# Attention phases in a linear-attention and two-MoE kernel: three one-chunk TensorE products become one strided product

### What does this kernel compute?

```python
mag = np.sqrt(a_re * a_re + a_im * a_im)
scale = np.minimum(mag, 0.999) / (mag + 1e-06)
a_re_n, a_im_n = (a_re * scale, a_im * scale)
for t in range(S):
    new_re = ar * S_re - ai * S_im
    new_im = ar * S_im + ai * S_re
    S_re, S_im = (new_re + kv, new_im)
    y[:, :, t] = np.einsum('bhd,bhde->bhe', q[:, :, t], S_re)
...
a = x @ w_a; b = x @ w_b; x = a * b @ w_out          # 3072 x 384, 1536 wide
...
out[mask] = gate_w[mask, None] * (np.maximum(xe @ w1[e], 0.0) @ w2[e])   # 8 experts, 1024 wide
```

### What was edited?

In `phases`, the three products that add chunk 0 to chunk 1, chunk 2 to chunk 3 and chunk 4 to chunk 5 become one. It reads chunks 0, 2 and 4 and writes chunks 1, 3 and 5, each chunk being 48 columns in a row. It stands where the first of the three stood. The two products with the pair sums stay; the second of them is now the last and raises `turned`.

```diff
-                pe.matmul(out[:, 1:2], ones, S[:, h, 0:1], start=False, stop=False)
+                pe.matmul(out[:, 1:NC:2], ones, S[:, h, 0:NC - 1:2], start=False, stop=False)
                 pe.matmul(out[:, 2:6], ones, pt[:, h, 0:1].to_broadcast([P, 4, DH]), start=False, stop=False)
-                pe.matmul(out[:, 3:4], ones, S[:, h, 2:3], start=False, stop=False)
-                pe.matmul(out[:, 4:6], ones, pt[:, h, 1:2].to_broadcast([P, 2, DH]), start=False, stop=False)
-                pe.matmul(out[:, 5:6], ones, S[:, h, 4:5], start=False, stop=True).then_inc(s["turned"], 1)
+                pe.matmul(out[:, 4:6], ones, pt[:, h, 1:2].to_broadcast([P, 2, DH]), start=False, stop=True).then_inc(s["turned"], 1)
```

### What did one profiled run look like?

One profiled execution on the slowest core, in us unless ns is written; L12 is line 12 of the kernel. 1 busy time (PEld: TensorE's weight loads), 2 busy tenths in 40 slices (PEclk: granted clock), 3 DMA queues, 4 the chain that ended last, 5 costly groups with the idle time before them and its releaser, 6 DMA issues.

```text
span 1316.2 us, 29321 instructions
## 1 busy us (share of the span) xinstructions
PE 1250.4 (95%) x12322; PEld 1093.8 (83%) x12322; DVE 709.1 (54%) x1032; ACT 657.8 (50%) x1236; POOL 177.5 (13%) x163
## 2 busy tenths in 40 slices
PE   6899999999999998999999999999999999999996
PEld 5888888888888888888888888888887899999996
DVE  5899999999999988411112111121123533334442
ACT  8888888888888756122222222212122444334442
POOL 1000000000000000121231422314134111111111
PEclk9999999999999999999999999999999999999998
DMA  7125556555556326400020010000003333344343
GB/s 138 38 56 152 157 161 192 181 180 154 152 157 168 121 75 229 144 0 24 1 49 1 15 34 1 24 1 25 1 7 90 86 116 119 137 139 136 136 141 117
DMA packets 198691, 126.87 MB, mean 96 GB/s; under 512 B 159388, under 2 KB 178627, under 8 KB 198576
## 3 DMA queue, kind: packets, MB, share of 16 engines
q1 hardware_dynamic: 192656, 115.43, 30.0%
q0 software_dynamic: 4352, 9.47, 2.0%
q10 hardware_dynamic: 1568, 0.30, 0.1%
HBM read 73.04 MB, written 53.70 MB: 96 GB/s over the span
## 4 chain that ended last, share of the span: by engine, by line
PE 58%; issue 1%; POOL 0%; DMA 0%; DVE 0%; POOLq 0%; ACT 0%; ACTq 0%
PE m_a L1533 12%; PE m_x L1547 11%; PE m_b L1533 11%; PE e_y L1683 10%; PE e_h L1671 10%; PE m_tr L1568 1%; PE e_tr L1641 1%; PE m_tr L1554 0%; PE m_tr L1561 0%; PE m_x L1646 0%; PE m_a L1578 0%; DMA xs_scratch<-x2s,pos 0%; DMA xe<-xs_scratch 0%; POOL xs_scratch L1328 0%; POOL out L1363 0%
## 5 line engine op out<-in xcount | busy, mean ns | idle before, releaser
L1440 DVE TENSOR_TENSOR pr<-asb,m_b 128x512 f32<-128x512 f32 x72 | 49.5, 688 | 338.0 <-ACT asb L1252 338.0
L1252 ACT COPY asb<-m_a 128x512 f32<-128x512 f32 x72 | 42.2, 586 | 345.3 <-PE m_b L1533 345.3
L886 PE MATMUL score<-QK 96*64 96x32 f32 x5376 | 181.0, 223 | 12.0 <-DVE QK L665 5.3
L886 PEld LDWEIGHTS score<-QK 96*64 96x64 f32 x5376 | 169.1, 138 | 26.4 <-DVE QK L665 10.0
L665 DVE TENSOR_TENSOR QK<-QK,E 96x1536 f32<-96x1536 f32 x80 | 140.4, 1755 | 4.1 <-PE score L886 4.1
L1340 POOL TENSOR_TENSOR pl<-pr,ph 128x512 fp32r<-128x512 f32 x71 | 91.5, 1289 | 332.4 <-ACT ph L1258 332.4
L1503 DVE SCALAR_TENSOR_TENSOR hl<-e_h,hh 128x512 fp32r<-128x512 f32 x64 | 44.3, 692 | 147.6 <-ACT hh L1295 144.1
L1671 PE MATMUL e_h<-xeh,early 128*128 128x512 f32 x384 | 119.8, 390 | 0.2 <-DVE xel L1494 0.2
L844 PE MATMUL turn<-msk,arena 128*96 128x128 f32 x576 | 85.3, 283 | 22.9 <-ACT QK L388 10.7
L844 PEld LDWEIGHTS turn<-msk,arena 128*96 128x96 f32 x576 | 56.1, 126 | 41.4 <-ACT QK L388 17.4
L1547 PE MATMUL m_x<-ph,WH 128*128 128x512 f32 x216 | 88.3, 409 | 0.6 <-POOL pl L1340 0.6
(11 more groups left out here) (248 smaller groups left out, 2873.3 us busy)
## 6 DMA issues: line engine op xcount, KB each, us to landing
xs_scratch<-zeros SPq DMA_DIRECT2D x12, 3072.0 KB, 11.2
raw<-w SPq DMA_DIRECT2D x19, 1536.0 KB, 6.9
xe<-xs_scratch SPq DMA_DIRECT2D x8, 768.0 KB, 6.4
arena<-a_re SPq DMA_DIRECT2D x32, 144.0 KB, 2.7
arena<-k SPq DMA_DIRECT2D x32, 144.0 KB, 2.8
arena<-q SPq DMA_DIRECT2D x32, 144.0 KB, 3.0
vB<-v SPq DMA_DIRECT2D x64, 72.0 KB, 2.8
x_scratch<-y_sb SPq DMA_DIRECT2D x32, 144.0 KB, 3.0
```

The source lines that it names most:

```text
L886: last = pe.matmul(score[n % 2][CH * g:CH * g + CH, a * HALF:(a + 1) * HALF], KT[i][0:R2, h, c * CH:(c + 1) * CH], x, start=True, stop=True)
L1252: act.copy(asb[:, n % 2, :], ap_[n % 2][:, 0:TW]).then_inc(s["a_out"], 1)
L1440: dve.tensor_tensor(pr[:, n % 2, :], asb[:, n % 2, :], bp_[n % 2][:, 0:TW], ALU.mult).then_inc(s["prod_done"], 1)
```

### How long did it take before?

| what | value |
|---|---|
| median of 3 runs | 1319.57 us (1319.46 to 1320.37) |
| the profiled execution, its own time | 1318.13 us |
| its span, first to last instruction | 1316.2 us |
| TensorE (PE) busy | 1250.4 us, 95% |
| TensorE weight loads (PEld) busy | 1093.8 us, 83% |
| VectorE (DVE) busy | 709.1 us, 54% |
| ScalarE (ACT) busy | 657.8 us, 50% |
| mean granted TensorE clock | 0.995 |

### Faster or slower?

The kernel now needs 0.77% less time.

| | before | after |
|---|---|---|
| median | 1320.13 us (1319.46 to 1324.77, 5 runs) | 1309.14 us (1307.96 to 1313.71, 5 runs) |
| ratio | | 0.9923, 95% interval 0.9904 to 0.9942 |
| profiled execution, its span | 1316.2 us | 1307.2 us |

The change makes the kernel faster by 0.8%: 10.2 us by the ratio, 11.0 between the medians; forecast were 10.0.

A forecast was written before the change was run, and what follows sets the result against it. VectorE was taken to be held by TensorE's phases through L374 and L606. 11 x 0.64 + 0.60 + 0.44 + 0.80 + 0.80 + 0.28 = 9.96 us off the 1319.57 median gave 1309.6 us, range 1307.0 to 1313.0.

The forecast's parts named there:

- The price of a record: TensorE's phases: weight loads set the pace at 0.11 us a record; five products at 1.21 us become three at 0.79.
- The chain: Attention stages: TensorE's phases release ScalarE's L374, which releases VectorE's L606; VectorE waits 0.55 us there in middle stages.
- The cap: Middle stages: of TensorE's 0.80 us only 0.64 arrives, as VectorE can take L606 no earlier.
- What is late next: Middle stages: VectorE itself, busy 29.40 of 29.90 us; the wait before L566 stays at 0.2 to 0.4.
- middle stages: Attention's 13 middle stages: 0.64 us saved in each of 11, 0.60 and 0.44 in the other two.
- small terms: Attention outside the middle stages: 0.80 us saved in stage 0, 0.80 in stage 14, 0.28 before the loop.
- rival D: Attention stages: extra TensorE idle time makes the clock fall, about 1.5 us each; 12 us slower, 1331.6; chance 0.03.
- A: Attention stages: all of TensorE's saving arrives, 12.6 us in all, 1307.0 us; chance 0.07.
- B: TensorE's phases: columns set the pace, not loads; nothing saved, 1319.6 us; chance 0.03.
- C: Merged product: strided PSUM output is slow, 0.48 us a record; 9 us slower, 1328.6 us; chance 0.03.
- E: Attention stages: dear merged record or an uncovered wait leaves 0.3 to 0.45 us a stage, 1312.6 to 1315; chance 0.10.

The follow-up runs named there:

- x1: Changed kernel, but only the products of chunks 0 and 2 merged, that of chunk 4 by itself and last; 1311.88 us, ratio 0.9947.
- x4: Kernel before, its three one-chunk products given 24 of 48 columns; stages of 30.52 us, whole time (1320.9 us) not comparable.
- x3: Changed kernel, merged product on three chunks in a row (wrong sum); 0.33 us from L865 to L866, the pair 0.49 long, as with the stride.
- x2: Changed kernel with the merged product left out (sum incomplete); stages of 29.89 us, whole time (1308.66 us) does not count.
- x8: Changed kernel with ScalarE's reciprocal root (L336) moved behind the first key rows' copies and L340; 1311.91 us, ratio 0.9952.
- x0_after: Changed kernel with one count read by the transfer queue in the last MoE stage tested against its bounds; 1309.57 us, ratio 0.9918.
- x9: Changed kernel with the edits of x7 and x8 together; 1312.61 us, ratio 0.995.
- x7: Changed kernel with the 3 MB of zeros a stage issued right behind the key and query loads; 1310.8 us, ratio 0.9944.

### Why was the prediction right, point by point?

**The price of a record** was right. Shown: five products at 1.21 and three at 0.79 us, as worked out; half the dose takes 0.44 us off the stage (x1), and half the columns nothing (x4). By its parts the 0.79 is 0.23, 0.29 and 0.27 from load to load, where 0.24, 0.33 and 0.22 were worked out. That the stride adds nothing is shown by x3.

**The chain** phases, L374, L606 was right. Shown: the wait before L606 is gone, and the stage is shorter by 0.64 us, the 0.55 of the row plus 0.09 that a VectorE instruction without a wait starts ahead of the shown end of the one before. With 0.55 alone the stages would have been 29.98.

**The cap** was right: TensorE's saving is 0.80 a stage or a little more (L374's wait fell to 0.66, not 0.75) and 0.64 arrive, since VectorE is ready no earlier. Shown by x2, which shortens the phases by another half microsecond and the stage by 0.01.

**What is late next** was half right. The wait before L566 stays at 0.2 to 0.3, as said. But "VectorE itself" was too simple: x8 takes that wait away, and the stage keeps its 29.9, because the way from L606 over ScalarE's row copies and TensorE's scores to the first keys is as long.

**The term that was too large** is that of the middle stages: 8.08 us forecast for 13 of them, 7.23 measured. The prediction took 0.24 off for two stages, and those two gained nearly what was forecast (0.64 and 0.45 us against 0.60 and 0.44). What it had at nothing is in three others, 0.79 us together. 0.46 of it is the late load: before the change ScalarE waited at least 0.46 us for the phases in every stage, so that a wait of 1.65 us for a_im cost nothing; the change used up 0.80 of that cover, and waits of 1.73 and 1.90 us now show. The other 0.33 are TensorE's two stops, which no term of the prediction had. The traces of before and of x1_two_merged show no such stop of 0.2 us or more between 30 and 500 us; those of x0_after and x3_contiguous show them at the same two places, near 324 and 354 us. Their cause stays open. Of the small terms stage 0 held, 0.82 against 0.80, and stage 14 with the way to the end nearly, 0.72 against 0.80. The 0.19 against 0.28 before the loop is luck, as said with the balance.

**The number** agrees better than its parts. The forecast of 1309.6 is the earlier runs' median less 9.96. Measured were 1309.14, which is also the profiled execution; against that of before, 1318.13 and with the same mean clock of 0.995, that is 9.0 us less. The sum was 1.0 too large, and it was taken from a median 1.4 above that profiled execution; the two nearly cancel. That the range holds the result is the prediction's merit, the agreement to 0.5 us is luck.

**The clock** (rival D) was mispriced and is not shown to come from the change. A fall inside attention cost 5.2 us in x9, not 1.5, as it lasted 13.5 us. Runs of one kernel differ with their mean clock: of the kernel before, on the chip of x7 to x9, the seven runs of 1317.0 to 1317.8 us have a mean clock of 0.995 and the six of 1320.4 to 1321.8 have 0.989 to 0.991. At 0.995 and 0.996 the changed kernel took 1308.0 to 1309.1. The kernel before has such runs too, up to 1324.8 at 0.988. In the changed kernel's profile the clock is 1.00 in every stage, and the rival's twelve us slower did not come.

**The rivals** A (x2), B (x4) and C (x3) are excluded by a run each. E had a right mechanism, a transfer ahead of the squares that is no longer covered, but at 0.46 us in all instead of 3 to 5.5.

### What carries over to other kernels?

Where a TensorE product has few columns, count weight loads and not columns: here an fp32 product with 128 weight columns costs 0.22 us with 24, 48 or 96 columns, and merging three by a stride was free. Such a saving is worth what the waiting engine waits, read at its own row with the small overlap of instructions that wait for nothing, and not what it saves on its own engine. In a schedule whose rings are all balanced to a few tenths of a microsecond, the next wait taken away reappears at the next place, and the slack that was spent may have been the cover of a transfer.

### What was not expected of the hardware?

- The two issues of one pair of loads took 0.96 us in most stages and up to 2.14 in some, with the same sizes and the same queue. The changed kernel, x0_after, x7 and x8 show it at the same place, near 340 us; the kernel before shows it at 193 us.
- TensorE stopped in the middle of one level's scores for 0.63 and 0.74 us, near 324 and 354 us, without a wait that the profile shows. x0_after (0.40 and 0.73), x3_contiguous (0.40 and 1.01) and x8 (0.69 and 1.09) have it at the same places, the kernel before, x1, x2 and x7 not at all.
- A 3 MB write issued ahead of 0.6 MB of loads made them late by up to 5.3 us for ScalarE and the kernel slower by 3%; the same write some 12 us ahead cost nothing that could be measured, though the four issues of the v loads behind it took about 8 us instead of 3 to 4.
- Attention's middle stages, all of the same instructions, ran at a granted clock of 1.00 in most profiled executions; in that of x9 the clock fell to 0.50 in two stages, for 13.5 us in the first. What sets it off there stays open.
